# Fused attention and two MLPs on one core: values products of the first eight heads in two halves, their scaling one step sooner, first weight casts one step later

## The chip, the cores and the metric

The kernel runs on one core of a Trainium2 chip. The time is device time in microseconds, from the start to the end of one execution. The engines of the core work at the same time and meet through semaphores: TensorE (PE in the profile) multiplies and transposes, its weight loads (PEld) overlap with that, VectorE (DVE) and ScalarE (ACT) work on SBUF and PSUM, GpSimd (POOL) on SBUF, and SyncE (SP) here only issues transfers.

## What is computed

Attention with softly capped scores over 2 x 12 heads (448 rows, 64 columns per head), then two MLPs of 768 to 2048 to 768 columns over the 896 rows, the first with an ELU, the second with a leaky ReLU. All is float32.

```python
scores = (1 / sqrt(64)) * q @ k.T
scores = cap * tanh(scores / cap)
attn = exp(scores - max(scores, -1))
attn = attn / (sum(attn, -1) + 1e-9)
x = (attn @ v)                       # heads side by side: 896 x 768
h = x @ moe_w_in;  g = where(h > 0, h, exp(min(h, 0)) - 1);  x = g @ moe_w_out
h = x @ moe2_w_in; g = maximum(0.01 * h, h);                 out = g @ moe2_w_out
```

## The kernel before

**Precision.** TensorE multiplies float32 as a rounded part and a rest (`hi` and `lo`, type fp32r), with three products where both sides are split. So q, k, v, the exponentials (`p_hi`, `p_lo`), the attention's output (`x_hi`, `x_lo`) and all weights (`w_hi`, `w_lo`) are split by some engine before TensorE uses them.

**Steps.** Attention runs in 55 steps; every head takes two of them, since a slot k is half of a head (224 rows of queries, as two tiles of 112). Each engine walks through the steps by itself, in an order written out by hand, and waits on semaphores. In step s:

- TensorE (from line 1179): the 8 transposes of slot s - 2 (L1065), the scores of slot s + 1 (L1051, L1052; they wait for tanh of slot s, since one PSUM place holds the scores), and in odd steps the values products of head (s - 5) / 2 (`values`, L1069). For the first eight heads (`DIRECT`) these are 12 matmuls, three for each of four chunks of 112 keys (L1078 to L1080); for the later heads 8 (L1083, L1084).
- ScalarE: tanh of slot s (L584), the two exponentials of slot s - 1 (L594), `p_high` of slot s - 2 (L603), which rounds the transposed exponentials.
- VectorE: two row maxima of slot s (L741), `p_low` of slot s - 2 (L748); in odd steps `invert` (L758), one over the denominators of head (s - 3) / 2; in even steps `scale_o` of head (s - 8) / 2 (L766). In steps 11, 15 and 19 it also casts one of the first three weight units to `w_hi` (`w_high`, L788).
- GpSimd: in even steps it splits k and q of head s / 2 + 2 (L497, L506, L509, L512), which waits for the scores of slot s + 1; in odd steps it takes the denominators (L530), splits x of a pair of heads in steps 11, 15, 19, 23 (`x_parts`, L543, L545), splits v of head (s - 3) / 2 (L521, L523), and in steps 13, 17 and 21 takes the rest `w_lo` of a weight unit (`split_w`, L550).
- SP's queue: in even steps the loads of k and q (they wait for GpSimd's splits), in step 8 also the first four weight loads of 384 KB, then `store_inv` of head (s - 4) / 2; in odd steps `load_inv` of head (s - 5) / 2 (it waits until the store has landed) and a load of v. Store and load turn the inverses from a column into a row that is the same in every partition (`inv_all`).

**Who waits for whom around the output.** `scale_o(h)` multiplies the finished output of head h in PSUM (`o_ps`, two places, by the head's parity) with `inv_all` and signals `o_read`. `values(h)` starts over in the place of head h - 2 and so waits for `o_read` of it; it also waits for `p_lo` of both slots of h and for its v. From head 8 on the output is taken unscaled (`take_o`, L776, L778). From step 24 on TensorE has products of the first MLP between those of attention.

Of the kernel before, what the change touches and what calls it, by code (L numbers as in the profile page):

```python
# [16 lines left out]
NQ = SEQ // QT  # L17
NHEAD = BATCH * HEADS
# [25 lines left out]
DIRECT = 8  # L44
# [34 lines left out]
def units_ending_at(s):  # L79

    if s not in MIXED:
        return []
    return [u for place in chunks_at(s) for u, cs in place if KC - 1 in cs]
# [66 lines left out]
def build(nc, qT, kT, v, w, cap, out, inv_rows):  # L150
    with ExitStack() as ctx:
# [8 lines left out]
        def sem(name):  # L160
            return ctx.enter_context(nc.semaphore(name))
# [47 lines left out]
        last = ctx.enter_context(ExitStack())  # L209
# [32 lines left out]
        def hi_rows(h):  # L242
            return slice(h % 2 * HD, h % 2 * HD + HD)

        def lo_rows(h):
            return slice((h + 1) % 2 * HD, (h + 1) % 2 * HD + HD)

        def o_bank(h):
            return o_ps[:, h % 2 if h < DIRECT else 0, 0:SEQ]

        def o_users(h):

            return h - 1 if h <= DIRECT and h >= 2 else h if h > DIRECT else 0
# [16 lines left out]
        def unit_hidden(u):  # L270
# [13 lines left out]
        v_hi_done, v_split = sem("v_hi_done"), sem("v_split")  # L284
        scores_done, tanh_done, neg_max_done = sem("scores_done"), sem("tanh_done"), sem("neg_max_done")
        exp_done, transposed, p_hi_done, p_lo_done = (sem("exp_done"), sem("transposed"), sem("p_hi_done"),
                                                      sem("p_lo_done"))
# [3 lines left out]
        pv_done, o_low_read, o_read, x_scaled = sem("pv_done"), sem("o_low_read"), sem("o_read"), sem("x_scaled")  # L291
# [63 lines left out]
        def loaded(r):  # L355
            return w_loaded[r % RAW], 16 * (r // RAW) + 16
# [6 lines left out]
        def w_source(n):  # L363

            stage, p, j = item_name(n)
            if p in SUMS:
                if stage == "blocks":
                    k = SUMS.index(p)
                    return s_sum[:, 2 * (j % 2) + k // 2, k % 2 * HALF:k % 2 * HALF + HALF]
                return s_sum[:, j, :]  # L370
            r = ITEM_RAWS[n][0] % RAW
            if stage == "blocks":
                return w_raw[:, r, HALF:UNIT] if p == "p2" or p == "p4" else w_raw[:, r, 0:HALF]
            return w_raw[:, r, :]

        def w_part(part, n):
            r, blk = place(n)
            if GEMM1 <= n < GEMM2[1]:
                return part[:, r, blk * P:blk * P + HALF]
            return part[:, r, :]  # L380
# [354 lines left out]
        def _(dve):  # L735
            def maxima(k):

                b, c = k % SOFT, k % 2
                dve.wait_ge(tanh_done, k + 1)
                for t in range(2):  # L740
                    nc.vector.tensor_scalar(soft[0:QT, b, t, :], soft[0:QT, b, t, :], neg_abs[0:QT, 0:1], BIG, ALU.mult,  # L741
                                            ALU.min, accum_out=neg_max[:, c, t:t + 1]).then_inc(neg_max_done, 1)

            def p_low(k):
                h, half = divmod(k, 2)
                cols = slice(half * 2 * QT, (half + 1) * 2 * QT)
                dve.wait_ge(p_hi_done, k + 1)
                nc.vector.tensor_tensor(  # L748
                    p_lo[:, h % 2, :, cols].rearrange("p (a b) q -> p a b q", a=2),
                    probs_of(k)[0:QT, :, 0:SEQ].rearrange("p a (b q) -> p a b q", b=2),  # L750
                    p_hi[:, h % 2, :, cols].rearrange("p (a b) q -> p a b q", a=2).bitcast(F32),
                    ALU.subtract).then_inc(p_lo_done, 1)

            def invert(h):
                dve.wait_ge(den_done, h + 1)
                if h >= 2:
                    dve.wait_ge(inv_stored[h % 2], 16 * (h // 2))
                nc.vector.reciprocal(row_inv[:, h % 2, :], row_den[:, h % 2, :]).then_inc(inv_done, 1)  # L758

            def scale_o(h):  # L760
                m, rows = h // 2, hi_rows(h)
                dve.wait_ge(pv_done, h + 1)
                dve.wait_ge(inv_loaded[h % 4], 16 * (m // 2) + 16)
                if m >= 2:
                    dve.wait_ge(x_lo_done, m - 1)
                nc.vector.tensor_tensor(x_raw[rows, m % 2, :].rearrange("r (t p) -> r t p", t=NQ),  # L766
                                        o_bank(h)[0:HD, :].rearrange("r (t p) -> r t p", t=NQ),
                                        inv_all[0:HD, h % 2, :].rearrange("r (p t) -> r t p", t=NQ), ALU.mult
                                        ).then_inc(o_read, 1)

            def take_o(h):
                m, rows = h // 2, hi_rows(h)
                dve.wait_ge(pv_done, h + 1)
                if m >= 2:
                    dve.wait_ge(x_lo_done, m - 1)
                nc.vector.tensor_copy(x_raw[rows, m % 2, :], o_bank(h)[lo_rows(h), :]).then_inc(o_low_read, 1)  # L776
                dve.wait_ge(o_low_read, h + 1 - DIRECT)
                nc.vector.tensor_tensor(x_raw[rows, m % 2, :], x_raw[rows, m % 2, :], o_bank(h)[rows, :], ALU.add  # L778
                                        ).then_inc(o_read, 1)

            def hidden(u):
                dve.wait_ge(act_done, u + 1)
                nc.vector.scalar_tensor_tensor(out=unit_hidden(u), in0=act_g[:, u % 2, :], scalar=1.0, in1=unit_bank(u),  # L783
                                               op0=ALU.subtract, op1=ALU.max).then_inc(g_done, 1)

            def w_high(n):
                dve.wait_ge(*loaded(n))
                nc.vector.tensor_copy(w_part(w_hi, n), w_source(n)).then_inc(w_hi_dve, 1)  # L788
# [168 lines left out]
            for s in range(STEPS):  # L957
                if s < SLOTS:
                    maxima(s)
                for u in units_ending_at(s - 1):  # L960
                    hidden(u)
                if 2 <= s <= SLOTS + 1:
                    p_low(s - 2)
                if s % 2 == 1 and 0 <= (s - 3) // 2 < NHEAD:
                    invert((s - 3) // 2)
                if s in (11, 15, 19):
                    w_high((s - 11) // 4)
                if s % 2 == 0 and 0 <= (s - 8) // 2 < DIRECT:
                    scale_o((s - 8) // 2)
                if s % 2 == 0 and DIRECT <= (s - 6) // 2 < NHEAD:  # L970
                    take_o((s - 6) // 2)
            for u in range(units_ending_at(STEPS - 1)[0], FIRST_UNITS):
# [60 lines left out]
        def _(pe):  # L1033
# [32 lines left out]
                                                   soft[0:QT, k % SOFT, t, c * QT:(c + 1) * QT], ident[:, :])  # L1066
                last.then_inc(transposed, 1)

            def values(h):  # L1069
                b = h % 2  # L1070
                pe.wait_ge(p_lo_done, 2 * h + 2)
                pe.wait_ge(v_split, h + 1)
                if o_users(h):
                    pe.wait_ge(o_read, o_users(h))
                if h < DIRECT:
                    o, v_hi, v_lo = o_bank(h)[0:HD, :], hi_rows(h), lo_rows(h)
                    for c in range(NQ):
                        nc.tensor.matmul(o, v_both[:, b, c, v_hi], p_hi[:, b, c, :], start=(c == 0), stop=False)  # L1078
                        nc.tensor.matmul(o, v_both[:, b, c, v_hi], p_lo[:, b, c, :], start=False, stop=False)
                        last = nc.tensor.matmul(o, v_both[:, b, c, v_lo], p_hi[:, b, c, :], start=False, stop=(c == NQ - 1))  # L1080
                else:
                    for c in range(NQ):
                        nc.tensor.matmul(o_bank(h), v_both[:, b, c, :], p_hi[:, b, c, :], start=(c == 0), stop=False)  # L1083
                        last = nc.tensor.matmul(o_bank(h), v_both[:, b, c, :], p_lo[:, b, c, :], start=False, stop=(c == NQ - 1))  # L1084
                last.then_inc(pv_done, 1)

            def product(dst, r, c, hi, lo, start, stop):
                blk = slice(c * P, (c + 1) * P)
# [91 lines left out]
            for s in range(STEPS):  # L1180
                before_scores, before_values, after_values = chunks_at(s)
                if 2 <= s <= SLOTS + 1:
                    transposes(s - 2)
                for u, chunks in before_scores:
                    hidden(u, chunks)
                if s + 1 < SLOTS:
                    score(s + 1)
                for u, chunks in before_values:
                    hidden(u, chunks)
                if s % 2 == 1 and 0 <= (s - 5) // 2 < NHEAD:  # L1190
                    values((s - 5) // 2)
                for u, chunks in after_values:
                    hidden(u, chunks)
            for u in range(MAT_UNITS, FIRST_UNITS):
# [39 lines left out]
```

## Time and profile before

| | before |
|---|---|
| median of three runs | 595.75 us (593.57 to 597.27) |
| the profiled execution | 599.19 us, span 597.4 us |
| TensorE busy | 567.0 us (95%), 2908 matmuls |
| VectorE, ScalarE, GpSimd busy | 467.6 (78%), 354.5 (59%), 281.3 us (47%) |
| mean granted clock of TensorE | 0.985 of full speed |
| attention's first eight heads | steps 2 to 23, about 10 to 80 us |

The profile is of one execution, taken by the hardware. The span runs from its first to its last instruction; the time has some 2 us more around it. Busy time is summed over an engine's instructions, overlaps counted once. A wait is shown in front of the instruction that waited, with the one that released it. Matmuls overlap in the pipeline, so their rate is read from the distance of their starts, not from their durations.

### The profile page before, as it was taken

How to read it: one execution, taken by the hardware profiler on the slowest of the kernel's cores; microseconds unless marked ns; L12 is line 12 of the kernel's file. 1: busy time of each engine (PE TensorE's matmuls, PEld its weight loads, DVE VectorE, ACT ScalarE, POOL GpSimd, SP SyncE). 2: the span in 40 equal slices, each digit the busy share in tenths (PEclk: the TensorE clock that was granted, in tenths of full speed). 3: DMA queues.
4: the chain of work that ended last, by engine and by line, in shares of the span. 5: the costliest groups of instructions: out<-in, count | busy, mean ns of one | idle time of the engine just before them, and what ended most of it. 6: DMA issues, size and time to landing. Idle time of an engine off the chain costs nothing. (4 is left out here: it accounts for less than half of the span.)

```text
span 597.4 us, 8605 instructions
## 1 busy us (share of the span) xinstructions
PE 567.0 (95%) x2908; PEld 505.0 (85%) x2908; DVE 467.6 (78%) x707; ACT 354.5 (59%) x606; POOL 281.3 (47%) x297
## 2 busy tenths in 40 slices
PE   6898989899999999999999999769999999999997
PEld 5676679788998999999999999669999998899997
DVE  5788888867776223898989898878888868999881
ACT  6998978989995445644644463344444445554440
POOL 6779998899986656551000004645556530000000
PEclk9999989999999999999999999879999999999999
DMA  5365543465332333335645330111111234546241
GB/s 169 101 173 135 106 100 101 152 146 137 90 84 70 88 115 114 116 105 181 191 132 180 111 106 27 54 54 54 53 54 54 78 108 150 167 133 211 81 154 58
DMA packets 34172, 67.07 MB, mean 112 GB/s; under 512 B 6864, under 2 KB 18768, under 8 KB 34128
## 3 DMA queue, kind: packets, MB, share of 16 engines
q1 hardware_dynamic: 33984, 66.28, 37.8%
q8 instruction: 24, 0.39, 0.3%
q10 hardware_dynamic: 144, 0.23, 0.1%
q14 instruction: 20, 0.16, 0.1%
HBM read 63.70 MB, written 2.80 MB: 111 GB/s over the span
## 5 line engine op out<-in xcount | busy, mean ns | idle before, releaser
L550 POOL TENSOR_TENSOR w_lo<-w_raw,w_hi 128x768 fp32r<-128x768 f32 (+1 forms) x62 | 101.9, 1644 | 153.2 <-ACT w_hi L614 153.0
L614 ACT ACTIVATE w_hi<-s_sum 128x768 fp32r<-128x768 f32 (+1 forms) x64 | 43.9, 685 | 75.3 <-DVE s_sum L858 44.2
L614 ACT ACTIVATE w_hi<-w_raw 128x768 fp32r<-128x768 f32 (+1 forms) x77 | 56.5, 736 | 33.7 <-PE o_ps L1091 16.0
L594 ACT ACTIVATE soft<-soft,neg_max 112x448 f32<-112x448 f32 x96 | 63.1, 662 | 2.1 <-DVE soft L741 2.1
L741 DVE TENSOR_SCALAR_CACHE_REDUCE soft<-soft,neg_abs 112x448 f32<-112x448 f32 x96 | 60.5, 668 | 1.9 <-ACT soft L584 1.6
L748 DVE TENSOR_TENSOR p_lo<-probs_t,p_hi 112x896 fp32r<-112x896 f32 x37 | 40.3, 1089 | 22.3 <-ACT p_hi L603 22.0
L550 POOL TENSOR_TENSOR w_lo<-s_sum,w_hi 128x384 fp32r<-128x384 f32 x32 | 38.4, 1217 | 32.6 <-ACT w_hi L614 32.5
L1089 PE MATMUL mlp_ps<-x_hi,w_hi 128*128 128x448 f32 x132 | 49.6, 376 | 0.0
L1091 PE MATMUL mlp_ps<-x_hi,w_lo 128*128 128x448 f32 x132 | 48.6, 368 | 0.0
L1090 PE MATMUL mlp_ps<-x_lo,w_hi 128*128 128x448 f32 x132 | 48.6, 368 | 0.0
L584 ACT ACTIVATE soft<-scores 112x896 f32<-112x896 f32 x47 | 43.0, 914 | 7.0 <-PE scores L1052 7.0
L1051 PE MATMUL scores<-k_hi,q_stack 128*112 128x448 f32 x94 | 36.9, 393 | 6.7 <-ACT soft L584 5.1
L603 ACT ACTIVATE p_hi<-probs_t 112x896 fp32r<-112x896 f32 x37 | 33.7, 911 | 14.0 <-PE probs_t L1065 14.0
L1065 PEld LDWEIGHTS probs_t<-ident,soft 112*112 112x112 f32 x296 | 30.5, 134 | 10.6 <-issue 6.5
L1065 PE MATMUL probs_t<-ident,soft 112*112 112x112 f32 x296 | 34.8, 260 | 4.7 <-DVE p_lo L748 4.0
L783 DVE SCALAR_TENSOR_TENSOR b<-act_g,mlp_ps 128x448 f32<-128x448 f32 x22 | 13.6, 618 | 27.3 <-ACT act_g L623 27.3
L1052 PE MATMUL scores<-k_lo,q_stack 128*112 128x448 f32 x94 | 34.6, 368 | 0.0
L858 DVE TENSOR_TENSOR s_sum<-w_raw 128x768 f32<-128x768 f32 (+1 forms) x32 | 28.5, 890 | 5.4 <-issue 3.1
L862 DVE TENSOR_TENSOR w_lo<-s_sum,w_hi 128x768 fp32r<-128x768 f32 x32 | 30.5, 952 | 1.4 <-ACT w_hi L614 1.4
L818 DVE TENSOR_TENSOR g_first<-b,g_first 128x896 fp32r<-128x896 f32 x24 | 30.0, 1250 | 0.8 <-ACT g_first L633 0.8
L818 DVE TENSOR_TENSOR g_last<-b,g_last 128x896 fp32r<-128x896 f32 x24 | 27.9, 1161 | 2.2 <-ACT g_last L633 2.2
L1091 PEld LDWEIGHTS mlp_ps<-x_hi,w_lo 128*128 128x128 f32 x132 | 25.1, 190 | 2.0
(230 smaller groups left out, 1750.6 us busy)
## 6 DMA issues: line engine op xcount, KB each, us to landing
w_raw<-w_units SPq DMA_DIRECT2D x120, 384.0 KB, 3.2
q_raw<-qT SPq DMA_DIRECT2D x24, 224.0 KB, 2.9
k_raw<-kT SPq DMA_DIRECT2D x23, 224.0 KB, 2.7
v_raw<-v_rows SPq DMA_DIRECT2D x24, 112.0 KB, 2.9
inv_all<-inv_rows SPq DMA_DIRECT2D x24, 112.0 KB, 3.2
y_t<-y_out SPq DMA_DIRECT2D x12, 224.0 KB, 2.8
inv_rows<-row_inv SPq DMA_DIRECT2D x24, 1.8 KB, 2.8
k_raw<-kT ACTq DMA_DIRECT2D x1, 224.0 KB, 3.2
```

The source lines that it names most:

```text
L550: pool.tensor_tensor(w_part(w_lo, n), w_source(n), f32(w_part(w_hi, n)), ALU.subtract).then_inc(w_lo_pool, 1)
L584: nc.scalar.activation(soft[0:QT, k % SOFT, :, :], scores_of(k)[0:QT, :, 0:SEQ], ACT.Tanh, scale=scale_reg).then_inc(tanh_done, 1)
L594: nc.scalar.activation(soft[0:QT, b, t, :], soft[0:QT, b, t, :], ACT.Exp, bias=neg_max[:, c, t:t + 1], scale=-1.0, accum_out=row_sum[:, h ...
L614: nc.scalar.activation(w_part(w_hi, n), w_source(n), ACT.Copy).then_inc(w_hi_done, 1)
L741: nc.vector.tensor_scalar(soft[0:QT, b, t, :], soft[0:QT, b, t, :], neg_abs[0:QT, 0:1], BIG, ALU.mult, ALU.min, accum_out=neg_max[:, c, t: ...
L748: nc.vector.tensor_tensor(p_lo[:, h % 2, :, cols].rearrange("p (a b) q -> p a b q", a=2), probs_of(k)[0:QT, :, 0:SEQ].rearrange("p a (b q) ...
L818: nc.vector.tensor_tensor(parts[:, 2:4, :], g_source(l, n)[0], f32(parts[:, 0:2, :]), ALU.subtract).then_inc(g_split, 1)
L1051: nc.tensor.matmul(dst[0:QT, t, 0:SEQ], q_stack[:, b, rows], k_hi[:, b, :], start=True, stop=False)
L1065: last = nc.tensor.transpose(probs_of(k)[0:QT, c // 2, col:col + QT], soft[0:QT, k % SOFT, t, c * QT:(c + 1) * QT], ident[:, :])
L1089: nc.tensor.matmul(dst, w_hi[:, r, blk], hi, start=start, stop=False)
L1090: nc.tensor.matmul(dst, w_hi[:, r, blk], lo, start=False, stop=False)
L1091: return nc.tensor.matmul(dst, w_lo[:, r, blk], hi, start=False, stop=stop)
```

## The change

Three things change, all in the steps of the first eight heads. `values(h)` becomes `values(h, chunks)`: chunks 0 and 1 (6 matmuls) run at the end of step 2h + 4, chunks 2 and 3 at the end of step 2h + 5, where all 12 stood. The waits stay in front of chunk 0, so they come a step earlier. `scale_o(h)` moves from step 2h + 8 to step 2h + 7, and the three casts of weights from steps 11, 15, 19 to 12, 16, 20. ScalarE, GpSimd and SP keep their orders.

```diff
--- before.py
+++ after.py
@@ -963,10 +963,10 @@
-                if s in (11, 15, 19):
-                    w_high((s - 11) // 4)
-                if s % 2 == 0 and 0 <= (s - 8) // 2 < DIRECT:
-                    scale_o((s - 8) // 2)
+                if s in (12, 16, 20):
+                    w_high((s - 12) // 4)
+                if s % 2 == 1 and 0 <= (s - 7) // 2 < DIRECT:
+                    scale_o((s - 7) // 2)
                 if s % 2 == 0 and DIRECT <= (s - 6) // 2 < NHEAD:
                     take_o((s - 6) // 2)
@@ -1066,23 +1066,25 @@
-            def values(h):
+            def values(h, chunks):
                 b = h % 2
-                pe.wait_ge(p_lo_done, 2 * h + 2)
-                pe.wait_ge(v_split, h + 1)
-                if o_users(h):
-                    pe.wait_ge(o_read, o_users(h))
+                if chunks[0] == 0:
+                    pe.wait_ge(p_lo_done, 2 * h + 2)
+                    pe.wait_ge(v_split, h + 1)
+                    if o_users(h):
+                        pe.wait_ge(o_read, o_users(h))
                 if h < DIRECT:
                     o, v_hi, v_lo = o_bank(h)[0:HD, :], hi_rows(h), lo_rows(h)
-                    for c in range(NQ):
+                    for c in chunks:
...
-                last.then_inc(pv_done, 1)
+                if NQ - 1 in chunks:
+                    last.then_inc(pv_done, 1)
@@ -1187,8 +1189,13 @@
-                if s % 2 == 1 and 0 <= (s - 5) // 2 < NHEAD:
-                    values((s - 5) // 2)
+
+                if s % 2 == 0 and 0 <= (s - 4) // 2 < DIRECT:
+                    values((s - 4) // 2, (0, 1))
+                if s % 2 == 1 and 0 <= (s - 5) // 2 < DIRECT:
+                    values((s - 5) // 2, (2, 3))
+                if s % 2 == 1 and DIRECT <= (s - 5) // 2 < NHEAD:
+                    values((s - 5) // 2, range(NQ))
```

On VectorE, steps 11 and 12 of before read as follows: maxima and `p_low` of slot 9, `invert` of head 4 and the first weight cast in step 11, then maxima, `p_low` of slot 10 and `scale_o` of head 2 in step 12.

```order
34 L741 TENSOR_SCALAR soft,neg_max<-soft,neg_abs 112x448 x2
35 L748 TENSOR_TENSOR p_lo<-mlp_ps,p_hi 112x4x224
36 L758 RECIPROCAL row_inv<-row_den 112x4
37 L788 CAST w_hi<-w_raw 128x768
38 L741 TENSOR_SCALAR soft,neg_max<-soft,neg_abs 112x448 x2
39 L748 TENSOR_TENSOR p_lo<-probs_t,p_hi 112x4x224
40 L766 TENSOR_TENSOR x_raw<-o_ps,inv_all 64x448
```

The same two steps of the change:

```order
34 L741 TENSOR_SCALAR soft,neg_max<-soft,neg_abs 112x448 x2
35 L748 TENSOR_TENSOR p_lo<-mlp_ps,p_hi 112x4x224
36 L758 RECIPROCAL row_inv<-row_den 112x4
37 L766 TENSOR_TENSOR x_raw<-o_ps,inv_all 64x448
38 L741 TENSOR_SCALAR soft,neg_max<-soft,neg_abs 112x448 x2
39 L748 TENSOR_TENSOR p_lo<-probs_t,p_hi 112x4x224
40 L788 CAST w_hi<-w_raw 128x768
```

`scale_o` of head 2 now stands in front of the maxima of step 12 and the cast behind them: the two have changed places.

On TensorE, this is step 12 of before with the first row of step 13: transposes of slot 10, scores of slot 13, transposes of slot 11.

```order
112 L1065 MATMUL probs_t<-ident,soft 112x112 x8
113 L1051 MATMUL scores<-k_hi,q_stack 112x448
114 L1052 MATMUL scores<-k_lo,q_stack 112x448
115 L1051 MATMUL scores<-k_hi,q_stack 112x448
116 L1052 MATMUL scores<-k_lo,q_stack 112x448
117 L1065 MATMUL mlp_ps<-ident,soft 112x112 x8
```

In the change the first half of head 4 stands between them:

```order
112 L1065 MATMUL probs_t<-ident,soft 112x112 x8
113 L1051 MATMUL scores<-k_hi,q_stack 112x448
114 L1052 MATMUL scores<-k_lo,q_stack 112x448
115 L1051 MATMUL scores<-k_hi,q_stack 112x448
116 L1052 MATMUL scores<-k_lo,q_stack 112x448
117 L1079 MATMUL o_ps<-p_hi,v_both 64x448
118 L1080 MATMUL o_ps<-p_lo,v_both 64x448
119 L1081 MATMUL o_ps<-p_hi,v_both 64x448
120 L1079 MATMUL o_ps<-p_hi,v_both 64x448
121 L1080 MATMUL o_ps<-p_lo,v_both 64x448
122 L1081 MATMUL o_ps<-p_hi,v_both 64x448
123 L1065 MATMUL mlp_ps<-ident,soft 112x112 x8
```

The transposes of slot 11 are six matmuls further back, and behind whatever these six wait for.

## Rows read from the trace of the kernel before

**Rows 1.** waits, 24 to 71 us: engine, line, releaser: us, times, longest

```profile
ACT p_hi L603 <- PE probs_t L1065: 4.4, 8, 0.9
```

**Rows 2.** timeline of TensorE: start us, us, engine line op out<-in [idle before <-releaser]

```profile
39.05 0.43 PE L1051 MATMUL scores<-k_hi,q_stack 128*112 128x448 f32 x1 [0.33 <-ACT soft L584]
...
40.35 0.39 PE L1078 MATMUL o_ps<-p_hi,v_both 112*64 112x448 f32 x1 [0.27 <-DVE x_raw L766]
...
42.81 0.93 PE L1065 MATMUL probs_t<-ident,soft 112*112 112x112 f32 x8
43.51 0.43 PE L1051 MATMUL scores<-k_hi,q_stack 128*112 128x448 f32 x1
...
44.39 0.93 PE L1065 MATMUL mlp_ps<-ident,soft 112*112 112x112 f32 x8
...
80.90 0.71 PE L1083 MATMUL o_ps<-p_hi,v_both 112*128 112x448 f32 x1 [1.80 <-DVE x_raw L778]
...
84.03 1.07 PE L1065 MATMUL probs_t<-ident,soft 112*112 112x112 f32 x8
```

**Rows 3.** timeline of ScalarE, columns as in rows 2

```profile
22.14 0.93 ACT L584 ACTIVATE soft<-scores 112x896 f32<-112x896 f32 x1
...
25.39 0.91 ACT L584 ACTIVATE soft<-scores 112x896 f32<-112x896 f32 x1
26.19 0.66 ACT L594 ACTIVATE soft<-soft,neg_max 112x448 f32<-112x448 f32 x1
...
27.49 0.90 ACT L603 ACTIVATE p_hi<-mlp_ps 112x896 fp32r<-112x896 f32 x1
28.29 0.91 ACT L584 ACTIVATE soft<-scores 112x896 f32<-112x896 f32 x1
...
37.99 0.92 ACT L584 ACTIVATE soft<-scores 112x896 f32<-112x896 f32 x1
...
47.51 0.92 ACT L584 ACTIVATE soft<-scores 112x896 f32<-112x896 f32 x1
...
81.99 0.67 ACT L594 ACTIVATE soft<-soft,neg_max 112x448 f32<-112x448 f32 x1 [1.17 <-DVE soft L741]
```

**Rows 4.** timeline of GpSimd, columns as in rows 2

```profile
31.65 0.56 POOL L497 TENSOR_SCALAR k_hi<-k_raw 128x448 fp32r<-128x448 f32 x1 [1.23 <-PE scores L1052]
...
38.11 0.56 POOL L497 TENSOR_SCALAR k_hi<-k_raw 128x448 fp32r<-128x448 f32 x1 [1.56 <-PE scores L1052]
...
51.75 0.56 POOL L497 TENSOR_SCALAR k_hi<-k_raw 128x448 fp32r<-128x448 f32 x1
...
75.88 0.19 POOL L530 TENSOR_SCALAR row_den<-row_sum 112x4 f32<-112x4 f32 x1
```

**Rows 5.** busy us of each engine in three windows, granted clock, DMA share, GB/s

```profile
38.00:86.00 48.00, 42.16 (x246) 32.09 (x245) 41.89 (x89) 41.59 (x86) 45.61 (x60) 0.96 0.51 128
...
84.00:115.00 31.00, 31.00 (x191) 28.41 (x190) 24.36 (x55) 25.87 (x51) 26.47 (x37) 0.99 0.43 129
...
82.00:84.00 2.00, 2.00 (x6) 1.65 (x6) 2.00 (x5) 1.40 (x4) 1.75 (x4) 0.50 0.67 163
```

**Rows 6.** timeline of SP's queue, then of VectorE, columns as in rows 2

```profile
35.39 1.85 SPq L452 DMA_DIRECT2D w_raw<-w_units  x4
37.29 0.44 SPq L429 DMA_DIRECT2D inv_rows<-row_inv  x1
42.75 0.45 SPq L446 DMA_DIRECT2D inv_all<-inv_rows  x1
...
43.93 0.67 DVE L741 TENSOR_SCALAR_CACHE_REDUCE soft<-soft,neg_abs 112x448 f32<-112x448 f32 x1
...
45.13 1.08 DVE L748 TENSOR_TENSOR p_lo<-probs_t,p_hi 112x896 fp32r<-112x896 f32 x1
46.13 0.94 DVE L766 TENSOR_TENSOR x_raw<-o_ps,inv_all 64x448 f32<-64x448 f32 x1
```

**Rows 7.** transfers into the inverses' tile, 20 to 90 us, issue to landing

```profile
DMA to landing us min/median/max: 2.9/3.4/3.9
```

More of the change, by code:

```diff
@@ L1081, in values @@
                 else:
-                    for c in range(NQ):
+                    for c in chunks:
                         nc.tensor.matmul(o_bank(h), v_both[:, b, c, :], p_hi[:, b, c, :], start=(c == 0), stop=False)
                         last = nc.tensor.matmul(o_bank(h), v_both[:, b, c, :], p_lo[:, b, c, :], start=False, stop=(c == NQ - 1))
-                last.then_inc(pv_done, 1)
+                if NQ - 1 in chunks:
+                    last.then_inc(pv_done, 1)
             def product(dst, r, c, hi, lo, start, stop):
```

## The prediction

> **Where I looked, and what bounds the kernel.** The change touches steps 4 to 23 of the attention loop, which the trace of before places at about 16 to 80 us. I read that stretch first by waits, then one engine after the other in the timeline. The waits [rows 1] show ScalarE standing still in front of `p_hi` (waiting for the transposes) 8 times for 4.4 us together, once in each even step from 6 to 20: in the odd step before, TensorE has put 12 values products between two sets of transposes. They take 42.81 - 40.35 = 2.46 us, 0.205 us each [rows 2].  So ScalarE paces these steps and TensorE delays it once in a head.
>
> What a step costs ScalarE without that wait: tanh of step 7 starts at 25.39, the exponentials at 26.19 (+0.80), `p_hi` at 27.49 (+2.10), the next tanh at 28.29 (+2.90) [rows 3]. From here T6 is the start of tanh in step 6, and so on.
>
> The second thing to see is GpSimd. Before its key split `k_hi` of steps 8 and 10 it still waits for TensorE's scores, 1.23 and 1.56 us. From 38.11 to 75.88 it has no wait at all [rows 4]; over 38 to 86 us it is busy 45.61 of 48 [rows 5]. Heads of that stretch take it 6.8 us (51.75 - 38.11 = 13.64 for two), while two steps of ScalarE alone would be 5.8. Whatever ScalarE gains there, GpSimd does not follow, and its row denominators of step 21 (75.88) release VectorE's `invert`, then the maxima, then the late exponentials of step 24 at 81.99, which wait 1.17 us for VectorE [rows 3, 4]. After that TensorE is full: 31.00 of 31 us from 84 to 115 [rows 5]. So the change is worth what it moves the end of GpSimd's chain; the rest of the program shifts with it.
>
> **The two halves, to step 11.** No matmul is added; 6 of the 12 move one step ahead, 6 x 0.205 = 1.23 us on each side. Transposes take 0.70 us (42.81 to 43.51), a set of scores 0.88 (43.51 to 44.39), say 0.9, and it can begin 1.06 us after its tanh begins (37.99 to 39.05) [rows 2, 3]. TensorE's step becomes 1.23 + 0.70 + 0.90 = 2.83 us, just under ScalarE's 2.90. Hence steps 6 to 11 should run at 2.90: T11 = 22.14 + 5 x 2.90 = 36.64 instead of 37.99 [rows 3], a gain of 1.35 us. GpSimd's step 8 starts when the scores of its step are done, 1.06 + 0.9 and 0.2 for the last matmul to drain after tanh begins: T8 = 27.94, so 30.15 instead of 31.65; its step 10 at about 36.1 instead of 38.11 [rows 4]. The values of the first halves find their `p_lo` and V ready here. Were nothing else changed, GpSimd would keep most of 2 us.
>
> **O scaled one step sooner.** `scale_o` of head 2 moves from step 12 to step 11 on VectorE. It needs 1/denominator of head 2, which travels by two transfers on SP's queue behind the first four weight loads. In before: weights issued at 35.39, the store of the inverses at 37.29; it has landed at 42.75, when SP issues the load back, and `scale_o` starts at 46.13 with no wait in front [rows 6]. That load took 2.9 to 3.9 us in this stretch [rows 7], and here at most 46.13 - 42.75 = 3.38, so it was barely in time. The change leaves SP's order alone; SP's step 8 comes 1.5 us earlier with GpSimd's (it waits for the query split), so the store lands at about 41.2 and the inverses are back between 44.15 (2.9) and 44.6 (3.38); I take 44.6, by the row of this very transfer. When does VectorE want them? `p_hi` of step 11 starts at T11 + 2.1 and is over by 39.65, `p_low` behind it takes 1.0 (45.13 to 46.13), so `scale_o` could start at 40.75. It stands for 3.8 us, with the row maxima of step 12 behind it, for which ScalarE's exponentials wait. TensorE stands too: the first values half of head 4, now in step 12, waits for `o_read` of head 2, and behind it in its queue stand the transposes and scores of step 13. It is idle from the end of the scores of step 12 (41.8) to 45.65.
>
> VectorE then gives 44.6 + 0.94 (scaling) + 1.2 (maxima, 43.93 to 45.13) [rows 6] = 46.75 for the exponentials of step 13, which take 1.3 (26.19 to 27.49) to 48.05; `p_hi` 0.8 to 48.85. T14 would be 48.85 against 47.51 [rows 3], 1.3 us late, the 1.35 us gone and as much again.
>
> The clock comes on top. After the 1.80 us wait at 80.90, which followed lighter work, eight values products took 84.03 - 80.90 = 3.13 us, 0.39 each [rows 2], and from 82 to 84 us the granted clock was 0.50, that is 1.2 GHz [rows 5]. A gap of 3.85 us I expect to do the same. Bound below: 0. Bound above: about as much work as there, 6 values (+1.1), transposes (+0.2) and the first half of the scores (+0.4): 1.7. Since ScalarE has 0.5 us of slack there, T14 goes to about 50.0 (+2.5 against before).
>
> From step 14 on ScalarE catches up, but GpSimd's step 14 starts only when the scores of that step are done: T14 + 1.06, held up by the values half and the transposes in front, 52.3 to 53.3, against 51.75 [rows 4]. I take 53.3, since the second half of head 4 and the transposes of step 14 stand in line. That is +1.5 us, and from there GpSimd has no slack, so its denominators of step 21 come at 77.4 instead of 75.88, and all behind them 1.5 us later. With the clock kept, step 14 starts at 51.5 and the end result is -0.2. Of the later `scale_o` I find none that waits: their transfers are back 0.5 us or more ahead.
>
> **First weights rounded one step later.** Three casts of VectorE, in steps 12, 16, 20, for products of step 24 and later. Cost 0 in the middle: the same work, covered by VectorE's idle time, and GpSimd's `split_w` of the next odd step needs them. The first is the tight one: behind the late maxima and a `p_low` it is done at about 48.7, some 0.75 us after GpSimd could take its `split_w`. That hides under the later wait of step 14; without this cover it would cost 0.75.
>
> **Sum.** -1.35 (steps 6 to 11) + 2.65 (the wait for the inverses) + 1.15 (clock) - 0.95 (caught up until GpSimd's step 14 sets the time) = +1.5 us. The profiled execution took 599.19, with a span of 597.4: 600.7. The median of the three runs, 595.75, is 3.44 below it; the same 1.5 us on it gives **597.2**.
>
> A weighing of a page: the Trainium skill, DMA: Bandwidth & Descriptors, section Anatomy of one DMA, gives a fixed cost of about 2.0 us per transfer (fitted on another path) and says completion latency makes most of it. The rows of this small transfer show 2.9 to 3.9 us [rows 7]. By the page's figure the inverses would be back 1.4 us sooner and the result would be near zero; I go by the rows. The same page, Issuing engines are not separate DMA queues, says that transfers share 16 engines whoever issues them; that is how the small store sits behind the 384 KB loads for over 5 us here.
>
> **Rivals.**
> 1. *The wait comes, but TensorE's clock holds or ScalarE's slack takes it up.* For it: only 1.8 us of idle and lighter work before is seen to end at the low clock, no case like this one. Then -0.2 us: 595.5. Chance 0.2.
> 2. *The inverses are in time, or VectorE's standing is absorbed.* The end is then GpSimd's chain, begun 2 us sooner and giving back some at x and V of head 6 (first half now wanted one step sooner): -1.5 to -2 us: 594.0. Against it: 3.8 us is far more than any slack in VectorE's rows. Chance 0.14.
> 3. *All of ScalarE's waits go and nothing replaces them.* 17 steps of 2.90 from 22.14 give 71.4 for step 23 instead of 77.00 at the present pace: -5.6 us: 590.2. GpSimd's full stretch speaks against it. Chance 0.03.
> 4. *Slower: TensorE stays at 1.2 GHz.* Place: steps 12 to 17, where, after the wait for the inverses, the first half of head 6 in step 16 waits again for V, which GpSimd splits behind x. At 0.39 instead of 0.205 us a step costs 10 matmuls x 0.185 = 1.9 us more; it decides once three or four steps in a row run so: +6 to +7: 602.2. After 80.90 the clock was back for the work that began at 84.03 (0.99 over 84 to 115) [rows 5], so most likely it doesn't stay low. Chance 0.05.
> 5. *Slower by a little:* a second short fall at that V wait, 1.2 to 1.5 us not covered: +3: 598.8. Chance 0.1.
>
> A rule speaks against this change: the Trainium skill, TensorE: Matmul & The Clock Gate, part 1, has the slow clock as the default and activity as what lifts it. By it a wait turns into slow matmuls behind it; the row at 80.90 agrees, and rival 5 is what a second such place would give.
>
> **How the numbers follow.** The forecast has 0.48, the rivals 0.2, 0.14, 0.03, 0.05 and 0.1. One per cent, 6 us, is about what a measurement of this kernel can tell from no change: its three runs span 3.7 us. Faster by over 1% needs all of rival 3 and luck: 0.02. Slower by over 1% is rival 4: 0.04. The rest, 0.94, is within 1%. The range reaches from rival 2 to rival 5, with half of the runs' scatter at either end: 593.4 to 600.0.
>
> **What would show it.** (a) In steps 6 to 11 ScalarE's waits for transposes gone, T11 near 36.6. (b) The first `scale_o` of step 11 with a wait of 3 to 4 us for the inverses, the maxima behind it, and the `o_ps` product of step 12 waiting as long; if that wait is under 1 us, rival 2. (c) Granted clock of 0.5 for some 3 us after 45.6; if 1.0, rival 1. (d) GpSimd without gaps from step 14 to 21, its `row_den` of step 21 at 77.4. (e) From step 24 on, the same times as before, shifted by one amount. The forecast is wrong if the later stretch changes on its own, or if GpSimd has gaps after step 14.

## The result, and the profile after

The changed kernel takes 601.68 us (median of 20 runs, 597.44 to 603.31) against 596.29 us for the kernel before in the same comparison (20 runs): a ratio of 1.008, 95% interval 1.0063 to 1.0096. It is slower by 0.8%, where 597.2 us and a range of 593.4 to 600.0 were forecast. The profiled execution, 602.94 us with a span of 601.1 us, is one of the slower ones: 17 of the 20 executions took 600.5 to 603.3 us, the other three 597.4 to 597.8.

The changed program's first steps happened to start about half a microsecond later in its profile, so times are compared from the start of tanh in step 6: 22.71 here, 22.14 in before [rows 3]. I call this T6. The rows of ScalarE's timeline in the changed kernel, with start us, us, engine line op, and the idle time before with its releaser:

```profile
22.71 0.93 ACT L584 ACTIVATE soft<-scores 112x896 f32<-112x896 f32 x1
...
37.21 0.97 ACT L584 ACTIVATE soft<-scores 112x896 f32<-112x896 f32 x1
...
48.03 0.67 ACT L594 ACTIVATE soft<-soft,neg_max 112x448 f32<-112x448 f32 x1 [4.02 <-DVE soft L741]
...
52.37 0.92 ACT L584 ACTIVATE soft<-scores 112x896 f32<-112x896 f32 x1 [0.51 <-PE scores L1052]
...
87.30 0.67 ACT L594 ACTIVATE soft<-soft,neg_max 112x448 f32<-112x448 f32 x1 [0.48 <-DVE soft L741]
```

Steps 6 to 11 take 37.21 - 22.71 = 14.50 us, before 15.85: the halves do what they should. Then tanh of step 14 starts 29.66 us behind T6 instead of 25.37, and the exponentials of step 24 come at 64.59 instead of 59.85 [rows 3]. SP's queue and VectorE show where it begins:

```profile
34.48 1.85 SPq L452 DMA_DIRECT2D w_raw<-w_units  x4
36.38 0.47 SPq L429 DMA_DIRECT2D inv_rows<-row_inv  x1
42.46 0.45 SPq L446 DMA_DIRECT2D inv_all<-inv_rows  x1
...
42.54 0.18 DVE L758 RECIPROCAL row_inv<-row_den 112x4 f32<-112x4 f32 x1 [1.12 <-DMA inv_rows<-row_inv]
45.85 0.94 DVE L766 TENSOR_TENSOR x_raw<-o_ps,inv_all 64x448 f32<-64x448 f32 x1 [3.14 <-DMA inv_all<-inv_rows]
46.72 0.67 DVE L741 TENSOR_SCALAR_CACHE_REDUCE soft<-soft,neg_abs 112x448 f32<-112x448 f32 x1
...
48.92 0.96 DVE L788 CAST w_hi<-w_raw 128x768 fp32r<-128x768 f32 x1
62.50 0.54 DVE L788 CAST w_hi<-w_raw 128x768 fp32r<-128x768 f32 x1
76.44 0.63 DVE L788 CAST w_hi<-w_raw 128x768 fp32r<-128x768 f32 x1
```

In before, `scale_o` did not wait at all [rows 6], and `invert` 0.29 us in step 11:

```profile
42.82 0.18 DVE L758 RECIPROCAL row_inv<-row_den 112x4 f32<-112x4 f32 x1 [0.29 <-DMA inv_rows<-row_inv]
```

Now the two stand 4.26 us in step 11, with the maxima of step 12 behind them. TensorE in the same place, and in step 16:

```profile
42.02 0.37 PE L1051 MATMUL scores<-k_hi,q_stack 128*112 128x448 f32 x1
...
46.94 0.60 PE L1079 MATMUL o_ps<-p_hi,v_both 112*64 112x448 f32 x1 [4.35 <-DVE x_raw L766]
...
49.21 1.70 PE L1065 MATMUL mlp_ps<-ident,soft 112*112 112x112 f32 x8
50.59 0.69 PE L1051 MATMUL scores<-k_hi,q_stack 128*112 128x448 f32 x1
...
52.17 0.36 PE L1079 MATMUL o_ps<-p_hi,v_both 112*64 112x448 f32 x1
...
62.06 0.38 PE L1079 MATMUL o_ps<-p_hi,v_both 112*64 112x448 f32 x1 [1.34 <-POOL v_both L523]
```

After the gap everything runs at half pace: six values products in 2.27 us (1.23 in before's pace), eight transposes in 1.38 us instead of 0.70 [rows 2]. The windows (busy us of PE, PEld, DVE, ACT, POOL, then granted clock, DMA share, GB/s) have the clock at 0.50, 1.2 GHz, for these 6 us:

```profile
46.00:52.00 6.00, 5.06 (x18) 3.97 (x19) 5.18 (x12) 2.33 (x5) 5.04 (x5) 0.50 0.44 101
```

GpSimd's timeline holds a second thing:

```profile
47.56 1.91 POOL L523 TENSOR_TENSOR v_both<-v_raw,v_both 112x256 fp32r<-112x256 f32 x1
...
55.29 0.57 POOL L497 TENSOR_SCALAR k_hi<-k_raw 128x448 fp32r<-128x448 f32 x1 [3.51 <-PE scores L1052]
...
61.92 1.54 POOL L497 TENSOR_SCALAR k_hi<-k_raw 128x448 fp32r<-128x448 f32 x1
...
75.02 1.65 POOL L521 TENSOR_SCALAR v_both<-v_raw 112x256 fp32r<-112x256 f32 x1
...
81.03 0.19 POOL L530 TENSOR_SCALAR row_den<-row_sum 112x4 f32<-112x4 f32 x1
```

Its step 14 starts 55.29 - 22.71 = 32.58 us behind T6, 29.61 in before: 2.97 us late. Its denominators of step 21 are 58.32 behind, 53.74 in before [rows 4]: 4.58 late. So 1.6 us more is lost between, on an engine without a wait. Three instructions are stretched by about 1 us, and each overlaps a weight cast of VectorE: 1.54 us for a `k_hi` that takes 0.56 elsewhere [rows 4], 1.65 for the first part of a V split (0.41 elsewhere), 1.91 for the second (0.73). The last of these, at 47.56, lies ahead of the wait of 3.51 us in front of step 14, which covers it. The other two, with a V row of 0.91 us behind the second, lose 2.4 us between steps 14 and 21. Before lost 0.8 us there, beside the two casts of that stretch (the `x_lo` takes 1.15 us elsewhere, the `x_hi` 0.56); the difference is the 1.6 us:

```profile
56.08 1.47 POOL L545 TENSOR_TENSOR x_lo<-x_raw,x_hi 128x448 fp32r<-128x448 f32 x1
69.06 1.02 POOL L543 TENSOR_SCALAR x_hi<-x_raw 128x448 fp32r<-128x448 f32 x1
```

### The profile page after: what moved, and what is told of

Its sections match the earlier page's. It is cut to its first block and busy times, and to the rows that moved or that the text cites. A ratio compares the mean times of both kernels' runs of the same rounds, so it can differ in the third digit from the quotient of the medians.

```text
span 601.1 us, 8605 instructions
## 1 busy us (share of the span) xinstructions
PE 567.0 (94%) x2908; PEld 507.4 (84%) x2908; DVE 468.1 (78%) x707; ACT 354.8 (59%) x606; POOL 283.7 (47%) x297
## 5 line engine op out<-in xcount | busy, mean ns | idle before, releaser
L1084 PE MATMUL o_ps<-p_hi,v_both 112*128 112x448 f32 x64 | 24.6, 384 | 4.4 <-DVE x_raw L778 2.9
```

## The experiments

Theory A: the kernel is late because `scale_o` of head 2 waits for inverses that travel behind the weights, and the low clock behind that gap adds to it. Rivals: B, GpSimd is full and the first half of head 6 wants V in step 16, behind the split of x; C, the new place of the casts stretches GpSimd's instructions. The table gives every run, with times of the profiled execution in us behind its T6 ("between" is from GpSimd's step 14 to its `row_den` of step 21); ratios to before carry 95% intervals.

| kernel | ratio | tanh 14 | GpSimd step 14 | row_den step 21 | between |
|---|---|---|---|---|---|
| before | 1 | 25.37 | 29.61 | 53.74 | 24.13 |
| changed | 1.008 (1.0063 to 1.0096) | 29.66 | 32.58 | 58.32 | 25.74 |
| e1_weights_spread | 1.0034 (1.0011 to 1.0056) | 23.89 | 28.86 | 56.37 | 27.51 |
| e2_before_spread | 1.0005 (0.998 to 1.0029) | 25.38 | 29.61 | 53.75 | 24.14 |
| e3_casts_back | 1.0036 (1.0015 to 1.0057) | 29.52 | 32.90 | 56.86 | 23.96 |
| e4_filled_gap | 1.003 (1.001 to 1.0049) | 27.14 | 30.06 | 55.77 | 25.71 |
| e9_spread_casts_back | 0.9984 (0.996 to 1.0008) | 24.21 | 27.76 | 52.79 | 25.03 |
| e10_spread_casts_back_v_first | 0.9963 (0.9939 to 0.9987) | 23.65 | 27.74 | 51.98 | 24.24 |
| e7_casts_alone | 1.0013 (0.9986 to 1.0041) | 25.45 | 31.83 | 56.84 | 25.01 |
| e5_halves_alone | 1.0278 (1.0236 to 1.032) | 34.77 | 37.69 | 68.94 | 31.25 |
| e6_scale_alone | 1.0026 (1.0002 to 1.0051) | 29.53 | 32.27 | 56.43 | 24.16 |
| e11_casts_ahead_of_p_low | 1.0046 (1.0021 to 1.0072) | 29.33 | 32.28 | 56.66 | 24.38 |
| e12_before_spread_v_first | 1.0008 (0.9985 to 1.003) | 25.38 | 29.62 | 53.57 | 23.95 |
| e13_v_first | 1.0079 (1.0055 to 1.0104) | 29.15 | 32.07 | 57.87 | 25.80 |

**The wait for the inverses taken away.**

```diff
-                if s == 8:
-                    for u in range(RAW):
-                        load_w(u)
...
                     store_inv((s - 4) // 2)
+                if s in (8, 11, 13, 15):
+                    load_w((8, 11, 13, 15).index(s))
```

> The changed kernel, but SP's queue issues the store of head 2's inverses ahead of the first weight load, and the other three weight loads in steps 11, 13 and 15. Theory A (the changed kernel is late because scale_o of head 2 stands in front of VectorE's queue waiting for inverses that travel behind the 1.5 MB of weights): that wait, 1.12 + 3.14 us in the changed kernel, is gone, so is TensorE's 4.35 us gap and its low clock behind it, and the time falls by 5 to 7 us below the changed kernel's, to 0.995 to 1.000 of the kernel before. Theory B (it is late because GpSimd is full and head 6 wants V one step sooner): the wait goes, but GpSimd's chain sets the end and the time stays within 2 us of the changed kernel's, 1.005 to 1.009 of before.

Measured: 1.0034. `scale_o` and `invert` wait for no transfer any more and tanh of step 14 is 5.8 us sooner than in the changed kernel, yet only some 0.45% come back, less than A expected. Theory B's wait is there instead, 4.03 us where the changed kernel had 1.34. TensorE's row in step 16, GpSimd's two instructions beside casts, and the window behind the gap (columns as before):

```profile
59.15 0.61 PE L1078 MATMUL o_ps<-p_hi,v_both 112*64 112x448 f32 x1 [4.03 <-POOL v_both L522]
...
42.90 2.01 POOL L496 TENSOR_SCALAR k_hi<-k_raw 128x448 fp32r<-128x448 f32 x1
...
56.46 1.60 POOL L520 TENSOR_SCALAR v_both<-v_raw 112x256 fp32r<-112x256 f32 x1
...
59.00:63.00 4.00, 3.85 (x15) 2.97 (x16) 0.66 (x4) 0.00 (x0) 3.84 (x7) 0.50 0.67 187
```

ScalarE ran ahead of GpSimd until TensorE met the V of head 6, late by the x split in front of it and by a cast. The gap and the low clock have moved four steps on. Neither A nor B alone is right.

The control, the same move in the kernel before:

> The kernel before with the same move of the weight loads on SP's queue, nothing else. It tells what that move is worth by itself: nothing in before waits for these inverses (scale_o of head 2 started without a wait), so both theories expect 0.998 to 1.002 of before. If it is faster by more, part of what e1 gives back isn't the inverses.

Measured: 1.0005 (0.998 to 1.0029), as expected: the spread loads are worth nothing by themselves.

**The casts.** In e3 they go back to steps 11, 15 and 19, the rest of the change stays:

```diff
-                if s in (12, 16, 20):
-                    w_high((s - 12) // 4)
+                if s in (11, 15, 19):
+                    w_high((s - 11) // 4)
```

> The changed kernel with the three weight casts of VectorE back in steps 11, 15 and 19. In the changed kernel three GpSimd instructions next to these casts took about 1 us longer than their like (1.54 for 0.56, 1.65 for 0.41, 1.91 for 0.73). Theory C (the casts' new place costs GpSimd about 1 us each, and GpSimd is full from step 14): the time falls by 1 to 2 us from the changed kernel's, about 1.005 of before. Theory A alone: no difference over 0.5 us, since the cast of step 11 then stands behind the waiting scale_o and is as late as now.

Measured: 1.0036, some 0.45% less than the changed kernel; theory C expected less than that, but its 1.005 lies within the interval. The wait for the inverses is as long as ever (tanh of step 14 29.52 behind T6), but from step 14 to 21 GpSimd takes 23.96 us instead of 25.74. Its row beside the last cast is 1.00 us where it is 0.57 without one, so a cast still costs 0.43:

```profile
72.33 0.53 DVE L788 CAST w_hi<-w_raw 128x768 fp32r<-128x768 f32 x1
...
72.28 1.00 POOL L543 TENSOR_SCALAR x_hi<-x_raw 128x448 fp32r<-128x448 f32 x1
```

What differs is what VectorE does ahead of the cast: here `invert`, 0.17 us; in the changed kernel a `p_low` of 1.08 us, which subtracts `p_hi` from the exponentials. So e11 keeps the even steps and puts the cast ahead of `p_low`:

```diff
+                if s in (12, 16, 20):
+                    w_high((s - 12) // 4)
                 if 2 <= s <= SLOTS + 1:
                     p_low(s - 2)
...
-                if s in (12, 16, 20):
-                    w_high((s - 12) // 4)
```

> The changed kernel with the three casts still in steps 12, 16 and 20, but ahead of p_low there instead of behind it. Theory C in its narrow form (what stretches GpSimd's instruction by 1 us is a cast that stands right behind a p_low, not the even step): the stretched instructions shrink to 0.3 to 0.5 us extra, and the time is as with the casts back, 1.003 to 1.005. If the even step itself matters, because GpSimd has other instructions there: the stretch and 1.007 to 1.009 stay.

Measured: 1.0046, and 24.38 us from step 14 to 21. The last cast and what GpSimd had beside it, 0.72 and 0.91 us for its usual 0.41 and 0.73:

```profile
75.13 0.73 DVE L788 CAST w_hi<-w_raw 128x768 fp32r<-128x768 f32 x1
...
74.73 0.72 POOL L521 TENSOR_SCALAR v_both<-v_raw 112x256 fp32r<-112x256 f32 x1
75.53 0.91 POOL L523 TENSOR_TENSOR v_both<-v_raw,v_both 112x256 fp32r<-112x256 f32 x1
```

By these rows the even step is not the cause, the `p_low` in front is; the time alone would not settle it, since the intervals of e11 and the changed kernel overlap. "Between" is 25.7 to 25.8 us in the three kernels with the changed kernel's casts and the inverses late (changed, e4, e13), and 24.0 to 24.4 with the casts elsewhere (e3, e11, e6, before); where the weights are spread, other waits fall in between and it can't be read so.

The trace of e4, a run described below, shows where the time goes. There the instruction held up by the first cast is `row_den`, 1.19 us for its usual 0.19, and it ends when the cast begins:

```profile
46.52 1.19 POOL L531 TENSOR_SCALAR row_den<-row_sum 112x4 f32<-112x4 f32 x1
...
46.70 1.07 DVE L749 TENSOR_TENSOR p_lo<-probs_t,p_hi 112x896 fp32r<-112x896 f32 x1
47.71 0.54 DVE L789 CAST w_hi<-w_raw 128x768 fp32r<-128x768 f32 x1
```

So here the time is lost in front of the cast, while `p_low` runs. A `p_low` without a cast behind it does not do this: beside the one at 51.59 in before, `k_hi` (51.75) takes its 0.56 us.
The Trainium skill, SBUF — State Buffer, section SBUF: two separate sides, has GpSimd and certain instructions of VectorE share a pair of ports under an exclusive lock, held for a whole instruction. The rows agree that one holds up the other; that GpSimd loses 1 us to a cast of 0.54 is more than the cast's own time, and e11 and e3 show it to depend on the instruction ahead.

The casts moved in before:

> The kernel before with only the three casts moved to steps 12, 16 and 20. Theory C (a cast straight behind a p_low holds up GpSimd's instruction of that moment for about 1 us, one behind the short invert for 0.3 to 0.45): GpSimd loses 3 x 0.6 = 1.8 us in its full stretch, and the end comes 1 to 2 us later: 1.002 to 1.003. If GpSimd has that much to spare: 1.000 with the stretched instructions there to see.

Measured: 1.0013 (0.9986 to 1.0041), inconclusive. The stretched instructions are there (1.41, 1.41 and 1.34 us for 0.56), and "between" is 0.9 us longer than in before, but the comparison can't tell 1.002 from none. The profile shows one thing more: TensorE's gap for `o_read` in step 13 is 1.28 us, where the longest such wait in before was 0.52 us, and the clock fell at it, 0.50 in the window from 50 to 52 us:

```profile
48.52 0.53 PE L1078 MATMUL o_ps<-p_hi,v_both 112*64 112x448 f32 x1 [1.28 <-DVE x_raw L766]
...
50.00:52.00 2.00, 2.00 (x7) 1.27 (x6) 1.83 (x6) 1.02 (x4) 1.92 (x3) 0.50 0.79 122
```

That is why GpSimd's step 14 is 2.2 us late here. The gap comes from the inverses more than from the cast: `scale_o` of step 12, behind the cast, waited 0.59 us for their transfer, whose store took 5.9 us to land (5.5 in before). The profile is of one of the slowest of its twelve executions (600.08 us, median 598.31), so its 3.1 us at `row_den` of step 21 can't be put down to the casts alone.

**The clock.** 22 extra matmuls, whose results nobody reads, run in the gap:

```diff
+                if s == 12:
+                    pe.wait_ge(p_lo_done, 10)
+                    for i in range(FILL):
+                        nc.tensor.matmul(mlp_ps[0:QT, i % 2, 0:SEQ], p_hi[:, 0, 0, 0:QT], p_hi[:, 0, 0, :], start=True, stop=True)
                 if s % 2 == 0 and 0 <= (s - 4) // 2 < DIRECT:
```

> The changed kernel with 22 extra matmuls on TensorE in step 12, between the scores and the first values half, whose results are not used (4.5 us of work at full clock, where TensorE idles 4.35 us). They keep the clock up; the wait for the inverses stays. Theory A with the clock as a multiplier: values half, transposes and scores behind the gap run at 0.205 and 0.09 us again instead of 0.38 and 0.17, tanh of step 14 starts 2 to 2.5 us sooner, and 1.5 to 2.5 us come off the end: 1.004 to 1.006 of before. If GpSimd alone sets the end, the end stays as it is: 1.008.

Measured: 1.003. The wait of `scale_o` for the inverses stays at 3.0 us. From VectorE's first maxima after it and TensorE's transposes and scores:

```profile
45.51 0.66 DVE L742 TENSOR_SCALAR_CACHE_REDUCE soft<-soft,neg_abs 112x448 f32<-112x448 f32 x1
...
47.74 0.93 PE L1066 MATMUL mlp_ps<-ident,soft 112*112 112x112 f32 x8
48.44 0.44 PE L1052 MATMUL scores<-k_hi,q_stack 128*112 128x448 f32 x1
...
49.31 0.36 PE L1080 MATMUL o_ps<-p_hi,v_both 112*64 112x448 f32 x1
```

TensorE has no gap in front of the values half, and the granted clock is 1.00 from 46 to 52 us. Transposes take 0.70 us again and the scores 0.87, tanh of step 14 starts 2.5 us sooner than in the changed kernel, and GpSimd's chain from step 14 on with it (30.06 instead of 32.58). More matmuls, less time: 2.5 of the 4.3 us by which tanh of step 14 was late were the clock, not the wait of `scale_o` itself.

**Both costs taken away together.** The diffs of e1 and e3 in one kernel:

> The changed kernel with both of the moves that helped alone: weight loads spread on SP's queue (1.0034) and casts back in steps 11, 15, 19 (1.0036). Theory A+C (the late inverses and the stretched GpSimd instructions are separate costs of 2.8 and 2.6 us): they add up, 0.998 to 1.0005. Theory B (what is left is head 6 wanting V in step 16, behind x on a full GpSimd; with the weights spread TensorE still stood 4.0 us there): a wait of 2 us or more stays in step 16 with the low clock behind it, and the time stays at 1.001 to 1.003.

Measured: 0.9984 (0.996 to 1.0008), the sum of both gains. A 2.46 us wait for V in step 16 is left, as B said, with a mean granted clock of 0.62 from 57 to 61 us. On top of this, e10 splits V ahead of x:

```diff
+                if s % 2 == 1 and 0 <= s // 2 - 1 < NHEAD:
+                    split_v(s // 2 - 1)
                 for m in range(PAIRS):
                     if s == x_step(m):
                         x_parts(m)
...
-                if s % 2 == 1 and 0 <= s // 2 - 1 < NHEAD:
-                    split_v(s // 2 - 1)
```

> The same, and on GpSimd the split of V stands ahead of the split of x in the steps that have both. Theory B: the wait for V in step 16 is gone (V is ready about 1.8 us sooner), no gap over 1 us before step 23, and the time is 0.995 to 0.998 of before, faster than it. If GpSimd's fullness and not the order sets the pace: the same as the run without this move, within 0.001.

Measured: 0.9963 (0.9939 to 0.9987), median 594.69 us: faster than the kernel before by 0.37% and than the changed one by 1.2%. The gap in step 16 is down to 1.28 us, and the clock stays up behind it:

```profile
55.44 0.39 PE L1078 MATMUL o_ps<-p_hi,v_both 112*64 112x448 f32 x1 [1.28 <-POOL v_both L522]
...
55.00:60.00 5.00, 4.56 (x30) 3.60 (x31) 4.61 (x11) 4.18 (x10) 4.92 (x7) 1.00 0.51 137
...
74.24 0.19 POOL L529 TENSOR_SCALAR row_den<-row_sum 112x4 f32<-112x4 f32 x1
```

Some of it was not as expected: a wait over 1 us is left. The intervals of e9 and e10 overlap, so what V first adds isn't settled; what both rest on is that GpSimd's denominators of step 21 come 1.0 and 1.8 us sooner than before. Two controls:

> The kernel before with the two moves of the best version that are not of the change: weight loads spread on SP's queue, V split ahead of x on GpSimd. A control: V is needed a step later in before, so nothing waits for it; 0.998 to 1.002. If it is at 0.996 to 0.998, the best version owes nothing to the halves and the sooner scaling.

Measured: 1.0008 (0.9985 to 1.003). The best version owes its gain to the change and not to the two moves alone, as far as the two intervals, which just touch, can tell.

> The changed kernel with only V split ahead of x on GpSimd. Theory B in part: TensorE's 1.34 us wait for V in step 16 goes, the 4.35 us gap in step 12 stays, and the end, which GpSimd's chain sets, gains 0 to 1.5 us: 1.005 to 1.008. Theory A alone: within 0.001 of the changed kernel's 1.008.

Measured: 1.0079 (1.0055 to 1.0104). V first without the other moves gives nothing; here the wait for V is not gone either but in step 18 (1.58 us).

**The parts of the change alone.**

> The kernel before with only the values products in two halves; scale_o and the casts stay where they were. The first half of head h in step 2h + 4 then needs scale_o of head h - 2, which VectorE does only near the end of the same step. Both theories expect a wait in every even step from 8 on: about 2 to 3 us each, six or seven of them, with transposes and scores behind it, so ScalarE's steps grow from 3.3 to over 4 us and the time to 1.01 to 1.03. It tells whether the halves need the sooner scaling.

Measured: 1.0278 (1.0236 to 1.032). Waits of the whole stretch from 24 to 86 us (engine, line, releaser: us in total, times, longest):

```profile
ACT p_hi L603 <- PE mlp_ps L1065: 18.4, 6, 4.0
PE o_ps L1079 <- DVE x_raw L766: 15.2, 6, 3.1
```

TensorE's first halves wait six times, 2.5 us each, for a `scale_o` of the same step. The halves can't be had without the sooner scaling. And the scaling without the halves:

> The kernel before with only scale_o moved one step sooner. Theory A: scale_o of head 2 waits in step 11 for the inverses here too, but TensorE needs its result only in step 13 and steps are longer, so the wait is 2.5 to 3.5 us and reaches ScalarE through the maxima of step 12 as 1 to 2.5 us; the 1.5 us that TensorE lost at o_read before are given back in part: 1.001 to 1.004. If the sooner scaling costs nothing without the halves: 0.998 to 1.000.

Measured: 1.0026 (1.0002 to 1.0051). `invert` and `scale_o` of step 11 wait 2.6 and 2.4 us for the two transfers, tanh of step 14 comes 4.2 us late, more than expected: TensorE's gap is 2.57 us in step 13 and the clock falls here too, 0.50 from 50 to 52 us. At `row_den` of step 21 it is 2.7 us, in the comparison 1.6.

## Why the prediction was wrong, point by point

**Steps 6 to 11: right.** -1.35 us was forecast for T11, and 14.50 against 15.85 us is that. T11 itself was to be near 36.6 and is 37.21, all of the later start.

**The wait in step 11: right in kind, too small by 0.7 us.** Counted from T6, the weights went out when forecast (34.48 less 0.57 is 33.9) and so did the store. But the store took 42.46 - 36.38 = 6.1 us to land where I had carried over before's 5.5, and the inverses were back at 45.3 instead of 44.6 in before's time. One row was a thin base: in the nine kernels that issue it behind the weights this store took 5.3 to 7.0 us.

**The clock: right in kind, half in size.** This is the first of the two steps that failed. I took +1.15 us, the upper bound of 1.7 less ScalarE's slack, and expected some 3 us at the low clock where it lasted over 6. The row at 80.90 had shown only values products at the low clock, so I scaled those and put the transposes at +0.2. They took +0.68, the values +1.04, and from the first scores matmul to tanh it is 1.78 us instead of about 1.1 (0.9 and the drain), +0.7: 2.4 us in all. The run with the filled gap gives 2.5 us back at tanh of step 14. With 0.7 for the transfer this makes tanh of step 14 late by 4.3 us, where the sum had 2.5; GpSimd's step 14 is 3.0 us late against 1.5.

**The casts: wrong.** "Cost 0 in the middle: the same work, covered by VectorE's idle time" looked at VectorE only. This is the second step that failed, a term put at nothing. The work is the same there; what it does to GpSimd was in before's trace already (0.8 us between steps 14 and 21), and the new place behind a `p_low` made it 2.4. GpSimd had nothing to spare, as the prediction itself said, so it went straight to the end: 25.74 - 24.13 = 1.6 us between steps 14 and 21.

**GpSimd's chain sets the end: right in the main.** Late by 4.6 us at `row_den` of step 21, late by 4.7 us at the exponentials of step 24, late by 0.8% (4.8 us) in the comparison. The two mis-sized terms and the one left out, 1.5 for step 14 and 1.6 for the casts, fill the distance between +1.5 and +4.6. How exactly the end follows can't be read from single executions: the spans of the two profiles differ by 3.7 us only, and in e6 and e7 `row_den` of step 21 is 2.7 and 3.1 us late where the comparisons give 1.6 and 0.8.

**The rivals.** Rival 5, a second fall of the clock at V in step 16, did not come in the changed kernel: the wait was there, 1.34 us, and the clock stayed at full. It came in e1, with 4.0 us. Rivals 1 and 2 fell with the rows of step 12. Rival 2's end is close to what e9 and e10 measure once the inverses are in time and the casts are back: 595.35 and 594.69 us. The range's upper end was set by rival 5 alone. It was to leave half of the runs' scatter of 3.7 us, 1.85, at either end, but leaves 0.6 below rival 2 and 1.2 above rival 5; even with 1.85 it would have ended at 600.7, short of 601.68. An error in the likeliest case's own terms was not provided for, and was 3.1 us; another 0.5 is that the kernel before had a median of 596.29 instead of 595.75 in the comparison.

**Left open.** By how much the rest of the program moves on its own: from tanh of step 25 to the end single executions took 506 to 511 us, whatever the kernel, which is why the time comes from the comparisons and the place from the profile. Why three of the changed kernel's 20 executions took some 4 us less than the others is not known. And that an instruction ahead of a cast lengthens what GpSimd loses was shown by place; the reason is not known.

## What to carry to other kernels

When a step is moved ahead, look first for a transfer that was just in time: a consumer that starts without a wait right behind a landing has no slack, and here 1.5 MB of loads issued ahead of a 1.8 KB store decided it. Price a stall on TensorE with the slow clock for all that follows it, transposes included; here it doubled the loss. And when an engine is full, count what its neighbour's moved instructions do to it, not only what they do on their own engine.

## What the runs showed of the hardware

- A VectorE cast from SBUF to SBUF (128 x 768, 0.53 us at its shortest) right behind a subtraction of 1.08 us held up GpSimd by 0.8 to 1.5 us; right behind an instruction of 0.17 us, or ahead of the subtraction, GpSimd lost 0.2 to 0.5 us, and nothing in e5. In e4 the 1.0 us by which `row_den` was held up lay ahead of the cast.
- TensorE's clock fell to 1.2 GHz in or within 1 us behind gaps of 4.35, 4.03, 2.57 and 2.46 us. Of two gaps of 1.28 us it fell at one (e7) and held at the other (e10); it held at one of 1.34 us (the changed kernel) and at one of 2.39 us (e5, ending at 44.22 us, granted clock 1.00 from 43 to 51): between 1.3 and 2.4 us the length of a gap does not tell. Eight transposes took 1.38 us at the low clock and 0.70 at the full one.
- A store of 1.8 KB issued behind four loads of 384 KB on the same queue landed after 5.3 to 7.0 us (nine kernels; 5.5 in before, 6.1 in the changed one), and after 2.6 to 3.2 us when it was issued ahead of them (e1, e2, e9, e10, e12); the median over such stores in the whole kernel is 2.8 us.
